# Sixteen coefficients moved from the middle to the end of the SBUF

### What does this kernel compute?

```python
# q, k, v: (2, 8, 768, 64)
scores = np.where(keep, q @ k.T / np.sqrt(64), -1e9)   # keep: first 4 keys, or the last 128
a = softmax(scores)                                    # rows; sum + 1e-9
x = (a @ v).transpose(0, 2, 1, 3).reshape(1536, 512)

h = x @ w_in                                           # (1536, 2048)
g = (a0 + a1*h + a2*h**2 + a3*h**3) / (1 + abs(b0)*abs(h) + abs(b1)*h**2 + 1e-6)
x = g @ w_out                                          # (1536, 512)

h = x @ w_in2
g = h / (1 + np.exp(-1.702 * h))
return g @ w_out2
```

### What does the change do?

`co` (64 bytes of each partition) is placed at the last multiple of 64 bytes below the end of the SBUF. All tensors placed from `rest` on start 64 bytes lower, and so do those placed at `g_at`, `lg_at`, `top_at` and `vm_at`. With the first free byte rounded up to 16512, `rest` was at 204992 (64 bytes past a multiple of 128) and is now at 204928 (a multiple of 128). No instruction, order, size or wait is changed.

```diff
         x_at = at[0]
         X = place("X", [P, TB, 2, KT, B, HALF], F32R)
         stage = place("stage", [P, 2, DM + KT * P])
-        co = place("co", [P, 16])
         rest = at[0]
...
         g_at = at[0]
         G = place("G", [P, 2, 2, N], F32R)
         p1 = place("p1", [P, HALF])
+        mlp_end = at[0]
         lg_at, top_at, vm_at = rest + 2 * N * 4, rest + 3 * N * 4, rest + 5 * N * 4
...
         attn_end = at[0]
+        at[0] = nc.sbuf_usable_end // 64 * 64 - 64
+        assert max(attn_end, mlp_end) <= at[0], (attn_end, mlp_end, at[0])
+        co = place("co", [P, 16])
         at[0] = w_at + EARLY * TILE
```

### What does the profiler show before the change?

One profiled execution on the slowest core, in us unless ns is written; L12 is line 12 of the kernel. 1 busy time (PEld: TensorE's weight loads), 2 busy tenths in 40 slices (PEclk: granted clock), 3 DMA queues, 4 the chain that ended last, 5 costly groups with the idle time before them and its releaser, 6 DMA issues. The chain is left out here.

```text
span 648.1 us, 10779 instructions
## 1 busy us (share of the span) xinstructions
PE 637.5 (98%) x3712; PEld 547.3 (84%) x3712; DVE 480.2 (74%) x961; ACT 425.0 (66%) x820; POOL 366.0 (56%) x406
## 2 busy tenths in 40 slices
PE   8999999999999999999999999999999999999997
PEld 6788888878888888888888888989888989899896
DVE  7889888788888888888888885476764676744443
ACT  5898988788886766666879977454544454443431
POOL 6667756544440000000137677998988898978740
PEclk9899999999999999999999999999999999999999
DMA  6734343133331000001111122121214121222101
GB/s 151 175 75 111 85 101 91 34 98 98 98 98 33 1 1 1 0 2 32 34 50 49 50 66 77 39 66 34 65 33 131 34 66 33 66 98 66 34 0 66
DMA packets 81430, 39.50 MB, mean 61 GB/s; under 512 B 42848, under 2 KB 75616, under 8 KB 81376
## 3 DMA queue, kind: packets, MB, share of 16 engines
q1 hardware_dynamic: 79744, 38.42, 21.2%
q10 hardware_dynamic: 1632, 0.39, 0.3%
HBM read 35.13 MB, written 3.15 MB: 59 GB/s over the span
## 5 line engine op out<-in xcount | busy, mean ns | idle before, releaser
L489 POOL TENSOR_TENSOR W<-wo_st,W 128x512 fp32r<-128x512 f32 x16 | 20.8, 1300 | 146.9 <-ACT W L1057 146.9
L614 PE MATMUL bank<-XS,WR 128*128 128x256 f32 x336 | 95.4, 284 | 0.4 <-DVE n L1369 0.4
L616 PE MATMUL bank<-XS,WR 128*128 128x256 f32 x336 | 95.1, 283 | 0.0
L615 PE MATMUL bank<-XS,WR 128*128 128x256 f32 x336 | 95.1, 283 | 0.0
L614 PE MATMUL bank<-G,W 128*128 128x512 f32 x192 | 76.0, 396 | 0.9 <-ACT X L939 0.9
L614 PE MATMUL bank<-X,W 128*128 128x512 f32 x192 | 76.1, 397 | 0.0
L614 PE MATMUL bank<-W,G 128*128 128x512 f32 x192 | 75.8, 395 | 0.0
L615 PE MATMUL bank<-W,G 128*128 128x512 f32 x192 | 75.7, 394 | 0.0
L616 PE MATMUL bank<-X,W 128*128 128x512 f32 x192 | 75.5, 393 | 0.0
L616 PE MATMUL bank<-G,W 128*128 128x512 f32 x192 | 75.5, 393 | 0.0
L616 PE MATMUL bank<-W,G 128*128 128x512 f32 x192 | 75.3, 392 | 0.0
(11 more groups left out here) (146 smaller groups left out, 1807.3 us busy)
## 6 DMA issues: line engine op xcount, KB each, us to landing
stage<-in_moe_w_in_dram SPq DMA_DIRECT2D x64, 256.0 KB, 2.9
stage<-in_moe_w_out_dram SPq DMA_DIRECT2D x16, 256.0 KB, 3.0
wo_st<-in_moe_w_out_dram SPq DMA_DIRECT2D x16, 256.0 KB, 2.6
q_nat<-in_q_dram SPq DMA_DIRECT2D x48, 64.0 KB, 2.2
v_nat<-in_v_dram SPq DMA_DIRECT2D x16, 192.0 KB, 3.0
k_nat<-in_k_dram SPq DMA_DIRECT2D x42, 64.0 KB, 2.2
out_dram<-out SPq DMA_DIRECT2D x6, 256.0 KB, 3.5
out_dram<-h SPq DMA_DIRECT2D x3, 256.0 KB, 3.4
```

Source lines behind the costliest of these rows:

```text
L489: g.tensor_tensor(W[:, 1, f, LO, :], wo_st[:, f % 2, :], W[:, 1, f, HI, :].bitcast(F32), ALU.subtract).then_inc(wo_lo, 1)
L614: pe.matmul(o, wh, mh, start=start, stop=False, skip_group_check=skip)
L615: pe.matmul(o, wh, ml, start=False, stop=False, skip_group_check=skip)
L616: return pe.matmul(o, wl, mh, start=False, stop=stop, skip_group_check=skip)
```

### How long did it take before?

| | |
|---|---|
| time, median of 3 runs | 650.02 us (649.15 to 650.26) |
| the profiled execution: time / span | 650.22 us / 648.1 us |
| TensorE matmul busy | 637.5 us, 98% |
| TensorE weight load busy | 547.3 us, 84% |
| VectorE busy | 480.2 us, 74% |
| ScalarE busy | 425.0 us, 66% |
| GpSimd busy | 366.0 us, 56% |

### What happened to the run time?

Change in run time: -0.8%.

The changed kernel took 644.89 us (median of 6 runs, 643.47 to 647.04) against 650.14 us of the kernel before on the same chip (649.15 to 651.29): a ratio of 0.992, 95% interval 0.9901 to 0.9938. It is 0.8% faster. The profiled executions took 644.01 and 650.22 us, their spans are 641.8 and 648.1 us.

What follows compares the result with a forecast made beforehand. The prediction took TensorE to bound the kernel. With matmuls unchanged (1.2 us at the most) and almost none of VectorE's 5.8 us reaching the end, it forecast 650.0 us, no change, range 648.6 to 651.2 us.

Steps and rivals of the forecast that it cites:

- That TensorE bounds the kernel: Both MLP stages: matmul queue busy 269.12 of 270.00 and 249.45 of 250.00 us; only attention leaves it idle.
- That matmuls cost the same on aligned and unaligned operands: MLP matmuls: X with W 397 ns, G streamed 396, G as weights 395; so no change expected.
- That 1 ns on each of the 1,152 matmuls that read G is the most: Matmuls reading G: 1,152 times 1 ns, 1.2 us at the most, with no clear sign.
- The way to the other side: Matmul rate depends on how two operands lie to each other: 4 ns on 1,152 matmuls, 4.6 us, 645.4 us; chance 0.17.
- VectorE and the scratch: VectorE's operation on sg and G: 12 may change by 0.48 us, 5.8 us of work; almost nothing reaches the end.

### Why was the prediction wrong?

The kernel became 0.8% faster, 644.89 against 650.14 us; the forecast was 650.0 us and no change.

**The main cause.** TensorE's matmuls with 512 columns follow each other faster when the operands that it reads, W, X and G, all lie a multiple of 256 bytes from each other. Before, G lay 64 bytes off that; moving the 64 bytes of coefficients away closed the gap. A step of the first MLP is 12 matmuls that stream X and then 12 that stream G, all against weights from W, and each half of it went from 2.77 to 2.72 us. Put back by itself, with all else as in the changed kernel, G at 64 bytes off brought 650.40 us (ratio to before 1.0011, 0.9996 to 1.0026). At 256 bytes off, G left the kernel at 644.98 us. With the whole layout 64 bytes higher, so that only the absolute addresses differ, it took 645.37 us.

The kernel before took 650.10 and 650.06 us (medians) on the two chips on which the variants were timed.

| G's distance from W, from X, modulo 256 bytes | half with X / with G, us | time, us |
|---|---|---|
| 64, 64 (before) | 2.77 / 2.77 | 650.14 |
| 0, 0 (after) | 2.72 / 2.72 | 644.89 |
| 64, 64 (G alone moved back) | 2.77 / 2.77 | 650.40 |
| 128, 128 (64 bytes padded behind the coefficients) | 2.74 / 2.79 | 650.44 |
| 128, 128 (all but G 64 bytes off again) | 2.73 / 2.79 | 649.74 |
| 0, 0 (whole layout 64 bytes higher) | 2.72 / 2.72 | 645.37 |
| 0, 0 (G 256 bytes higher) | 2.72 / 2.72 | 644.98 |
| 64, 0 (X moved with G) | 2.75 / 2.75 | 647.91 |

**That TensorE bounds the kernel: right.** It was busy 269.11 of 270.00 us in the first MLP's window after as before. For that reason matmuls that start 4 ns sooner after each other shorten the whole time.

**That matmuls cost the same on aligned and unaligned operands: wrong, and the step that failed.** The forecast compared the mean durations of three groups in one and the same kernel, 397 ns for X with W, 396 for G with W and 395 for W with G, and took the first for an undisturbed yardstick because neither X nor W moves. It was not undisturbed: it fell to 390 ns when G was moved. In each step the 12 matmuls on X come right behind the 12 on G, and they were slowed along with these, by 2.77 - 2.72 = 0.05 us a half. Equal means said that all groups were slow alike. The third group mixed the two G2 buffers, which hold the weights of the second MLP's last products in turn, one aligned with W and one not; a matmul took 228 and 233 ns with them; its mean hid the contrast that would have answered the question. The starts in two successive steps of the second MLP, 4.90 and 4.79 us for the same 21 matmuls, stood in the profile before and would have shown it.

**That 1 ns on each of the 1,152 matmuls that read G is the most: mis-sized.** By its own difference of 1 to 2 ns the bound was 2.3 us, and the set of matmuls was another. In the first MLP both halves gained about 4 ns a matmul, that with X included, 4.17 us in all from its first matmul to its last. In the second MLP the 12 steps with weights in the moved buffer gained, 4.90 - 4.79 = 0.11 us for 21 matmuls; that is 1.3 us of the 1.54 us by which the stage became shorter. The two stages together gained 5.7 us; the medians differ by 5.25.

**The way to the other side was the right one.** The rival, a matmul rate that depends on how two operands lie to each other, was priced at 4 ns on each of 1,152 matmuls and 645.4 us, and given a chance of 0.17. The mechanism was right, and so was the size for one matmul. That its time came so close was partly luck: it counted all 576 matmuls on G2 in the second MLP, of which only half lie on the moved buffer, and left out those on X in the first MLP, which gained as much as those on G. It should have had the larger chance, since it asked only for what the two G2 buffers already showed.

**VectorE and the scratch: right that nothing comes of them.** VectorE's operations on G took 683 and 1376 ns before and 684 and 1366 after (medians). Nor does the place of the scratch, the intermediate results of the MLPs that VectorE and ScalarE read and write, disturb TensorE: two kernels whose scratch differs by 64 bytes, with G at a distance of 128 in both, had the same halves of a step within 0.01 us; and with G at 64, moving the scratch from a distance of 64 to 0 left both halves at 2.77 us. The Trainium skill, "SBUF — State Buffer", section "SBUF: two separate sides", says of the ports that "PE, ACT, and DVE's dedicated pair never wait on anyone"; for the scratch these runs agree. The same page of the Trainium skill, in the table under "A bandwidth-pool intuition that's wrong (but worth ruling out)", gives TensorE a second, independent read port for loading weights. If that is taken to mean that the two reads never disturb each other, wherever they lie, it does not fit here: moving X and G by 64 bytes against the weights in W cost 0.03 us a half, while moving all three together cost nothing.

**What stays open.** How the loss divides is argued from sizes. With X and G both 64 bytes off W, a step takes 5.50 us; with G alone off, 5.54; with none off, 5.44. So about half of the loss seems to come from the distance between streamed operand and weights, and the rest from changing between streamed operands of unlike place. For the second speaks that, with G 128 bytes off, only the first three matmuls on X behind those on G took longer, 0.70 us, and the next three 0.68; with G 64 bytes off, the first nine on X were slow (253.26 - 251.17 = 2.09 us, 232 ns each), and why they stay slow so long is not explained. Only distances of 0, 64, 128 and 256 bytes were tried, and what in TensorE or the SBUF causes the loss was not measured.

### What carries over to other kernels?

Where TensorE is busy without gaps, look at the spacing of starts of equal matmuls, not at their mean duration, and compare the same operation on two buffers: a few ns of difference point to where operands lie. Then shift one operand alone by 64, 128 and 256 bytes and time it; here equal places modulo 256 of all operands with 512 columns were worth 0.8%, and alignment to 128 alone was worth nothing. A small tensor in the middle of the layout decides the place of all that follows it, so put odd-sized ones at the end.

### What did the runs show that was not expected?

An unmoved pair of operands can be slowed by its neighbours: X with W, at a distance of 0 in all kernels but one, took there 2.77 us for 12 matmuls behind a G at 64, 2.73 to 2.74 behind a G at 128, and 2.72 behind a G at 0.

A distance of 0 is not the best for every shape. In the kernel with X and all behind it moved by 64, the streamed operand of the 256-column matmuls alternates by token block between a buffer over W and one over X. With the one over W, at a distance of 0 from its weights, 36 of them took 450.33 - 446.02 = 4.31 us; with the one over X, at 64, 482.51 - 478.27 = 4.24 us, 1.6% less. In that kernel this gave back part of what the first MLP lost.
